# Moving the streamed rows and weight tiles of a fused attention and two-layer MLP kernel to other SBUF offsets

### Which function is being tuned?

```python
qn = q / (norm(q, axis=1) + 1e-6);  kn = k / (norm(k, axis=1) + 1e-6)
s = kn.transpose(0, 2, 1) @ qn / tau           # 256 x 256 per batch
a = softmax(s, axis=-1)
x = (v @ a).reshape(B * N, C)
h = x @ w_in
x = (h - tanh(h)) @ w_out                      # first layer
out = (sigmoid(x @ w_gate) * (x @ w_val)) @ w2_out   # second layer
```

### What was edited?

The constants that are not streamed move ahead of the weights, `w7` starts at 2,048, `gp` moves from behind `work` to directly behind `xp`, and `s_sb` and `ident` stay at the end.

```diff
--- before.py
+++ after.py
@@ -88,17 +88,19 @@
 
         LINE = 512
         ROW = N * 4
-        W7 = 1152
+        CONST = 1152
+        W7 = 2048
         UNIT7 = 2 * 7 * P * 4
         WO = after(W7, 12 * UNIT7)
         XP = after(WO, 16 * 2 * C * 4)
-        RAW = after(XP, 11 * 2 * LINE * 4)
+        GP = after(XP, 11 * 2 * LINE * 4)
+        RAW = after(GP, 4 * 2 * LINE * 4)
         STMP = after(RAW, 2 * CK * ROW)
         WORK = after(STMP, 2 * ROW)
-        GP = after(WORK, 6 * ROW, 64)
-        OUT = after(GP, 4 * 2 * LINE * 4)
+        OUT = after(WORK, 6 * ROW)
         STAGE = after(OUT, 2 * CK * ROW)
-        CONST = after(STAGE, 3 * 4096)
+        SCORES = after(STAGE, 3 * 4096)
+        IDENT = after(SCORES, 2 * C * 4)
 
         w7 = at("w7", [P, 12, 2, 7, P], F32R, W7)
         wo = at("wo", [P, 16, 2, C], F32R, WO)
@@ -110,14 +112,14 @@
         out_sb = at("out_sb", [P, 2, CK, N], F32, OUT)
         w7_raw = at("w7_raw", [P, 2, 8, P], F32, STAGE)
         wo_raw = at("wo_raw", [P, 2, 2, C], F32, STAGE + 8192)
-        s_sb = at("s_sb", [P, CK, C], F32, CONST)
-        ident = at("ident", [P, P], F32, CONST + 2048)
-        ones = at("ones", [P, P], F32, CONST + 2560)
-        norm = at("norm", [P, 2, CK], F32, CONST + 3072)
-        norm_x = at("norm_x", [P, 2, CK], F32, CONST + 3104)
-        stat = at("stat", [P, 3, CK], F32, CONST + 3136)
-        warm = at("warm", [P, 1], F32, CONST + 3168)
-        tau_sb = at("tau_sb", [P, 1], F32, CONST + 3200)
+        s_sb = at("s_sb", [P, CK, C], F32, SCORES)
+        ident = at("ident", [P, P], F32, IDENT)
+        ones = at("ones", [P, P], F32, CONST)
+        norm = at("norm", [P, 2, CK], F32, CONST + 512)
+        norm_x = at("norm_x", [P, 2, CK], F32, CONST + 544)
+        stat = at("stat", [P, 3, CK], F32, CONST + 576)
+        warm = at("warm", [P, 1], F32, CONST + 608)
+        tau_sb = at("tau_sb", [P, 1], F32, CONST + 640)
 
         QK_SLOTS = 4
         qk_raw = at("qk_raw", [P, QK_SLOTS, 2, G, C], F32, W7)
```

### Where does the old version spend its time?

The page is one execution under the profiler, slowest core; times in us unless marked ns, Lnnn a source line. Parts: engine busy times, 40 slices in busy tenths (PEclk is TensorE's granted clock), DMA queues, the critical chain, the costliest instruction groups (busy, mean ns, idle before and its releaser), DMA issues.

```text
span 2196.6 us, 27816 instructions
## 1 busy us (share of the span) xinstructions
PE 2180.8 (99%) x9653; PEld 1816.4 (83%) x9653; DVE 1420.3 (65%) x2143; ACT 1312.7 (60%) x2202; POOL 318.3 (14%) x471
## 2 busy tenths in 40 slices
PE   9999999999999999999999999999999999999999
PEld 8788888888878888888888888888888888888887
DVE  5676666666766656666556777767776665566654
ACT  5676666666765565555557656666676555555554
POOL 0432121221660000000044000000067000000000
PEclk9999999999999999999999999999999999999999
DMA  9101212111120010110211101101112001011000
GB/s 310 39 19 58 67 39 67 52 64 62 42 64 27 12 38 1 38 38 1 62 39 53 38 1 38 38 1 38 57 39 67 27 12 38 1 38 38 1 20 19
DMA packets 56795, 93.58 MB, mean 43 GB/s; under 512 B 4432, under 2 KB 40528, under 8 KB 56656
## 3 DMA queue, kind: packets, MB, share of 16 engines
q1 hardware_dynamic: 56656, 91.82, 12.6%
HBM read 67.14 MB, written 24.66 MB: 42 GB/s over the span
## 4 chain that ended last, share of the span: by engine, by line
PE 97%; DMA 1%; POOL 1%; ACT 1%; DVE 1%; issue 0%; SPq 0%; ACTq 0%; DVEq 0%
PE ring L340 50%; PE acc L340 41%; PE acc L522 2%; PE ring L522 2%; PE ring L587 1%; DMA raw<-x_kept 1%; PE acc L546 0%; PE acc L587 0%; POOL w L482 0%; DMA qk_raw<-k 0%; ACT out_sb L959 0%; POOL wo L490 0%; DVE work L1182 0%; DVE stmp L1147 0%; ACT w L804 0%
## 5 line engine op out<-in xcount | busy, mean ns | idle before, releaser
L340 PE MATMUL ring<-xp,w 128*128 128x502 f32 x5040 | 1278.0, 388 | 3.4 <-DVE work L1182 3.2
L340 PEld LDWEIGHTS ring<-xp,w 128*128 128x128 f32 x5040 | 948.3, 188 | 196.0 <-DVE work L1182 4.9
L340 PE MATMUL acc<-gp,wo 128*128 128x502 f32 x4032 | 1054.0, 391 | 0.8 <-DVE gp L1233 0.3
L340 PEld LDWEIGHTS acc<-gp,wo 128*128 128x128 f32 x4032 | 758.8, 188 | 155.4 <-DVE gp L1228 1.3
L1182 DVE TENSOR_TENSOR work<-ring,work 128x502 f32<-128x502 f32 x240 | 163.3, 681 | 257.7 <-PE ring L340 257.4
L937 ACT ACTIVATE gp<-work 128x502 fp32r<-128x502 f32 x144 | 90.2, 626 | 327.9 <-DVE work L1208 327.9
L1174 DVE TENSOR_TENSOR ring<-ring,work 128x502 f32<-128x502 f32 x240 | 165.3, 689 | 171.9 <-PE ring L340 170.5
L1228 DVE TENSOR_TENSOR gp<-work,gp 128x502 fp32r<-128x502 f32 x240 | 168.2, 701 | 101.6 <-ACT gp L937 92.1
L1233 DVE TENSOR_TENSOR gp<-work,gp 128x502 fp32r<-128x502 f32 x240 | 165.4, 689 | 103.5 <-ACT gp L945 103.5
L868 ACT ACTIVATE work<-ring 128x502 f32<-128x502 f32 x240 | 141.4, 589 | 114.4 <-PE ring L340 112.4
L862 ACT ACTIVATE ring<-ring 128x502 f32<-128x502 f32 x240 | 138.0, 575 | 19.8 <-PE ring L340 1.1
(11 more groups left out here) (100 smaller groups left out, 1598.2 us busy)
## 6 DMA issues: line engine op xcount, KB each, us to landing
raw<-v_t SPq DMA_DIRECT2D x24, 502.0 KB, 5.1
x_kept<-out_sb SPq DMA_DIRECT2D x24, 502.0 KB, 3.0
raw<-x_kept SPq DMA_DIRECT2D x24, 502.0 KB, 5.1
out_t<-out_sb SPq DMA_DIRECT2D x22, 502.0 KB, 3.3
wo_raw<-w_out SPq DMA_DIRECT2D x28, 256.0 KB, 3.0
qk_raw<-q SPq DMA_DIRECT2D x24, 256.0 KB, 2.7
qk_raw<-k SPq DMA_DIRECT2D x24, 256.0 KB, 3.0
qk_raw<-q SPq DMA_DIRECT2D x15, 384.0 KB, 3.9
```

The costliest lines, as they stand in the source:

```text
L340: ins = nc.tensor.matmul(out, w[c][a], x[c][d], start=first and n == 0, stop=last and n == len(terms) - 1, skip_group_check=True)
```

### How fast was the old version?

| | before |
|---|---|
| median of three runs | 2,197.2 us |
| the profiled execution, by its span (its own time stands nowhere else) | 2,196.6 us |
| TensorE matmul busy | 2,180.8 us (99%) |
| weight loads busy (overlap the matmuls) | 1,816.4 us (83%) |
| VectorE busy | 1,420.3 us (65%) |
| ScalarE busy | 1,312.7 us (60%) |
| GpSimd busy | 318.3 us (14%) |
| chain of waits that ended last | TensorE 97% |
| granted TensorE clock, 200 us to 2,150 us | 1.00 |

### Faster or slower?

New time over old: 0.9893, so faster.

| | before | after |
|---|---|---|
| median, us | 2,196.91 (4 runs, 2,196.45 to 2,203.01) | 2,175.27 (4 runs, 2,174.78 to 2,176.03) |
| ratio | | 0.9893, 95% interval 0.9881 to 0.9905 |
| span of the profiled execution, us | 2,196.6 | 2,172.8 (its own time 2,174.78) |
| TensorE matmul busy, us | 2,180.8 | 2,156.2 |

What follows compares the result with a forecast made beforehand. The prediction took TensorE, busy 99% of the span, as the bound. A vanished `gp` surcharge, 15.4 plus 5.8 us, would give 2,176 us; it expected an unchanged pace and forecast 2,196 us, range 2,175 to 2,201 us.

Steps and rivals of the forecast that it cites:

- likeliest case: Whole kernel: TensorE's pace stays, and with it the time, 2,196 us; chance of within 0.3%: 0.52.
- TensorE sets the time, and only its pace can change it: TensorE, busy 99% of the span: moved tiles act only through its operand pace, or by slowing another engine enough.
- Products on `gp` pay 6.7 ns in the first layer and 3.3 ns in the second, 21 us in all; if that is alignment, 2,176 us: `gp` products, both layers: a vanished surcharge gives back 15.4 and 5.8 us; chance of faster 0.38.
- The two terms: `gp` surcharge given back: 2,304 first-layer products at 6.7 ns, 15.4 us; 1,728 second-layer products at 3.3 ns, 5.8 us.
- the surcharge: Extra start-to-start time of `gp` products over `xp` ones at 223 ns: 230 ns in the first layer, 227 in the second.
- The surcharge differs between layers at the same addresses, so an offset alone can't be all of it; the likeliest case is that the pace stays, 2,196 us: `gp` products, 6.7 against 3.3 ns by layer: offset not the whole cause, so pace and time stay.
- those two rivals of the prediction: `gp` products: other engines' writes into `gp`, or the semaphore before each group, explain the surcharge as well; no separate chance.
- `xp` has no row that says it pays for its place: `xp` products: moving `xp` from 1,152 to 0 past a multiple of 2,048 has no profile row showing a cost there.
- `gp` is at a multiple of 64 but not of 128, and the weights at 128 past 512 for both: Streamed rows and weights: `gp` at 704 past a multiple of 2,048, so its surcharge may be one of alignment.
- The slower branch: Vector operations on moved `work` and `stmp` grow, VectorE waits go from 3.2 to 12 us: 2,206 us; chance of slower 0.10.

### Why was the prediction wrong in its likeliest case?

The main cause: TensorE's products were slower whenever the streamed rows and the weight tiles didn't start at the same offset modulo 256 bytes; 64, 128 and 160 bytes apart were tried, and all three cost. In the kernel before, `w7`, `wo` and `xp` shared one offset (128) and `gp` was 64 bytes off it; the change gave all of them the same. With that one distance put back (`gp` moved by 64 bytes in the new kernel) the time was 2,198.5 us, the old time. With all four tiles moved together to 128 past a multiple of 512, or to 192, it stayed at 2,175.2 and 2,175.0 us, the new time, so neither multiples of 2,048 nor of 512 matter in themselves. With the weights alone put back, `xp` and `gp` still shared one offset, yet both groups were slow and the time was 2,203.7 us: what counts is the rows against the weights, and not only one stream against the other.

All runs in one table, each by the place of its rows. A distance is the start of a streamed row less that of a weight tile, modulo 256; busy times are those of the two groups of products.

| what was run | distance of `xp` | distance of `gp` | `xp` busy, us | `gp` busy, us | median, us |
|---|---|---|---|---|---|
| before the change | 0 | 64 | 1278.0 | 1054.0 | 2,196.9 |
| after the change | 0 | 0 | 1273.0 | 1033.6 | 2,175.3 |
| new kernel, `gp` 64 bytes up | 0 | 64 | 1278.1 | 1054.1 | 2,198.5 |
| old kernel, `gp` at 128-byte multiple | 0 | 128 | 1277.4 | 1050.6 | 2,195.7 |
| old kernel, `gp` 32 past a 128-byte multiple | 0 | 160 | 1275.6 | 1051.8 | 2,194.1 |
| old kernel, `gp` at 128-byte multiple and `xp` 64 bytes up | 64 | 128 | 1294.8 | 1046.0 | 2,206.6 |
| new kernel, weights alone put back | 128 | 128 | 1289.3 | 1046.7 | 2,203.7 |
| new order, all at 128 past 512 | 0 | 0 | 1273.0 | 1033.6 | 2,175.2 |
| new order, all at 192 past 512 | 0 | 0 | 1272.9 | 1033.5 | 2,175.0 |
| new order, all at 128 past 512 but `gp` 256 bytes up | 0 | 0 | 1272.9 | 1033.5 | 2,176.6 |

The kernel before was timed again beside each set of experiments, at 2,199.0 to 2,199.4 us; the intervals given with each run refer to that.

Point by point:

- "TensorE sets the time, and only its pace can change it": right. It was busy for 99% before and after; the idle time ahead of the two large groups went from 4.2 to 4.0 us in all, while their busy time fell by 25.4 us.
- "Products on `gp` pay 6.7 ns in the first layer and 3.3 ns in the second, 21 us in all; if that is alignment, 2,176 us": the sum was nearly right, but by luck. The `gp` products lost 20.4 us, and the time was 2,175.3 us. The two terms were read from one group of six products in each layer; over all groups of a stretch of each layer the surcharge is 5.2 ns and 4.6 ns, so that the 15.4 us of the first layer are about 12 and the 5.8 us of the second about 8, an estimate from these paces and the 2,304 and 1,728 products. The two errors cancel, and the sum left out the `xp` products, which gave 5.0 us more.
- "The surcharge differs between layers at the same addresses, so an offset alone can't be all of it; the likeliest case is that the pace stays, 2,196 us": this is the step that failed, in its premise and in its conclusion. The surcharge hardly differs: the median length of a `gp` product was 392 ns in both layers, and the groups of three in the second layer, which weren't read, average 228.9 ns a product against 227.1 for the groups of six; in the first layer the average is 228.7, not the 230 that the one group read gave. And moving addresses alone took the surcharge away in both layers, to 385 ns at the median and to 1.34 us for six, with the semaphores and the writes into `gp` by other engines still there. Moving `gp` by 64 bytes brought all of it back, so those two rivals of the prediction explain none of it.
- "`xp` has no row that says it pays for its place": right about its place, and yet its products gave 5.0 us. With `xp` and the weights in their new places and only `gp` 64 bytes off, `xp` busy was back at 1278.1 us. In the old kernel only the `xp` products straight after a `gp` product were slow, 229.0 ns to the next start against 223.5 for the others; in the new one these take 223.0. The cost comes from `gp`'s offset and also reaches the product behind each `gp` group.
- "`gp` is at a multiple of 64 but not of 128, and the weights at 128 past 512 for both": the rows were compared with round numbers rather than with the weights. `gp` at a multiple of 128 in the old kernel won back only 3.4 us of the 20.4; the useful reading was that the one slow stream was also the one whose offset differed from that of its weights.
- The slower branch, in which vector operations on moved rows grow and open waits: not seen. The VectorE operation that the prediction named, which combines product results in `work`, took 681 ns and takes 680, and TensorE waited 3.2 us for it and waits 2.8.

What stays open is the mechanism below this rule. Weight loads overlap the products and kept their 188 ns whatever the offsets, so the traces show only that the matmuls lengthen (392 to 385 ns at the median of the `gp` products), not what holds them. Distances modulo 256 other than 0, 64, 128 and 160 weren't tried, so a difference of less than 64 bytes may or may not cost; nor were `w7` and `wo` put apart from each other. Why the cost of a `gp` product 128 bytes off also depends on where `xp` lies (17.0, 12.4 and 13.1 us with `xp` at 0, 64 and 128) isn't shown either.

### What carries over to other kernels?

When TensorE is busy all the time and two groups of the same shape start at different distances, compare the SBUF offsets of the streamed rows with those of the weight tiles, and give both the same offset modulo 256 bytes: here that is worth 1.1% and costs nothing. Larger alignment isn't needed, and aligning only one of the two can lose: with the streams at multiples of 2,048 and the weights 128 off, this kernel was slower, at 2,203.7 us, than the one it came from. And before an argument rests on a difference between two stages, take it from all products of each: one group of six, rounded to 0.01 us, showed a factor of two that wasn't there. A move of a few bytes tests the cause itself.

### What did the runs show of the hardware?

- A 502-column fp32r product with its own weight load starts 223 ns after the one before (1.34 us for six) when rows and weights share an offset modulo 256, and on the mean of a whole kernel's group 226 to 228 ns after it when they don't (1.36 to 1.38 us in the groups of six shown), at a granted clock of 1.00, the 2.4 GHz level, in both cases.
- The cost isn't even: 64 bytes apart cost `gp` 20.4 us, 128 apart 17.0, 12.4 or 13.1 us (with `xp` at 0, 64 or 128), 160 apart 18.2 us. Each is the busy time less 1033.6.
- Where the weights lie relative to the streamed rows changes the pace of the matmuls, while the loads themselves stay at 188 ns. The Trainium skill, TensorE: Matmul & The Clock Gate, section Step-by-step: what each phase is for, says that TensorE has two independent SBUF read ports, so that loading the next weights doesn't steal read bandwidth from the running matmul. The trace agrees that weight loads overlap (1,809.8 us of them under 2,156.2 us of matmuls), but moving the weights alone by 128 bytes modulo 256 cost 29.4 us of matmul time; the measurement decides.
- The tiles that only the other engines use aren't what counts. In the old kernel `raw` and `work` lay 0 and 32 bytes from the weights modulo 256; in the new kernel with `gp` 64 bytes up they lay 64 and 96 from them, and yet both groups of products took the same time in the two kernels, within 0.1 us.
